# Attention, dense layer and routed experts in one kernel: the routed rows of 34 tiles transposed by two-byte transfers, narrower weight splits, and result tables spread over tiles

### What is the reference?

```python
scores = scale * np.matmul(q_c, k_c.transpose(0, 1, 2, 4, 3))      # chunks of 64
attn = softmax(scores); x = np.matmul(attn, v_c)                   # -> (2304, 512)
h = x @ w_in; g = h * np.clip(h + 3.0, 0.0, 6.0) / 6.0             # d_ff 2048
x = g @ w_out
noisy = x @ w_gate + np.log1p(np.exp(x @ w_noise)) * noise         # 8 experts
top2, top2_w = the two largest and their softmax
for e in range(E):                                                 # d_ff 1024
    for k in range(2):
        mask = top2[:, k] == e
        h = np.maximum(x[mask] @ w1[e], 0.0)
        out[mask] += top2_w[mask, k, None] * (h @ w2[e])
```

### What was edited?

Tiles 6 to 39 get their rows transposed as the hidden rows are: VectorE copies `xg` as two-byte halves (`halve_rows`), one transposing transfer of the SyncE queue turns them, ScalarE merges them into `xT` (`merge_rows`) and makes the high part from it (`rows_high`), VectorE the low part (`rows_low`). This is done two tiles ahead; in the queue the transfer for the rows of g+2 stands ahead of the two for the hidden rows of g. TensorE's loop loses its transpose. GpSimd splits the experts' weights in steps of 256 columns; half of expert 1 is loaded and split earlier. Of the gathers of the lower results two are under way at once. The last part of the gate, the places of the results and the rows of the results move to other places in VectorE's order.

```diff
@@ -179,7 +181,10 @@
...
         flips = place("flips", [P, 6, T], F32)
+        x_halves = place("x_halves", [P, 2 * DM], U16)
         assert at[0] <= X1T_AT
+        xT_halves = place("xT_halves", [P, 2 * KD, P], U16, X1_AT + 3 * DM * 4 + 2 * half_bytes)
+        xT = place("xT", [P, KD, P], F32, ZERO_AT)
         past = place("past", [P, 2 * T, E - 1], F32, big_at)
@@ -285,9 +294,11 @@
...
         SCATTERS = 2 * TB * 16
+        FIRST_X = EARLY + 3
         LAST = 3
...
         WARM_LONG, WARM_SHORT = 16, 8
+        AHEAD = 4
         CLEAR = (G - 1) // (T - TB - 1)
@@ -380,10 +391,11 @@
...
             load_expert(0)
+            load_expert(1, range(2))
             early = [sp.value_load(early_row[0:1, g:g + 1], min_val=0, max_val=ROWS - P) for g in range(EARLY)]
...
             sp.dma_start(xg[:, :], xs[bass.ds(early[0], P), :]).then_inc(xg_loaded, 16)
-            load_expert(1)
+            load_expert(1, range(2, 4))
             for g in range(1, EARLY):
@@ -402,11 +414,32 @@
...
+            def turn_rows(g, first=False):
+                sp.wait_ge(x_halved, g - FIRST_X + 1)
+                sp.sem_inc(wait_carrier, 1)
+                if not first:
+                    sp.wait_ge(x_merged, g - FIRST_X)
+                sp.sem_inc(wait_carrier, 1)
+                sp.dma_start_transpose(out=xT_halves[:], in_=x_halves[:]).then_inc(x_turned, 16)
...
                 turn_half(EARLY, s, first=True)
-            with sp.Fori(EARLY + 1, GL - 1) as g:
+            for s in range(2):
+                turn_half(EARLY + 1, s)
+            turn_rows(FIRST_X, first=True)
+            for s in range(2):
+                turn_half(FIRST_X - 1, s)
+            turn_rows(FIRST_X + 1)
+            for s in range(2):
+                turn_half(FIRST_X, s)
+            turn_rows(FIRST_X + 2)
+            with sp.Fori(FIRST_X + 1, GL - 2) as g:
+                turn_rows(g + 2)
                 for s in range(2):
                     turn_half(g, s)
+            for s in range(2):
+                turn_half(GL - 2, s)
@@ -468,22 +501,29 @@
...
-            def split_expert(p):
-                for c in range(8):
-                    piece = slice((p % 2) * SLOT + c * SUB, (p % 2) * SLOT + (c + 1) * SUB)
-                    raw = EXraw[:, c * SUB:(c + 1) * SUB]
+            def split_expert(p, parts=range(8)):
+                for c in parts:
+                    at_w = (p % 2) * SLOT
                     if c % 2 == 0 and p == 1:
...
                         pool.wait_ge(ex_fetched[c // 2], 16 * (p - 1))
-                    nc.gpsimd.tensor_scalar(W[HI][:, piece], raw, 1.0, 0.0, ALU.mult, ALU.add).then_inc(ex_hi, 1)
-                    pool.wait_ge(ex_hi, 8 * (p - 1) + c + 1)
-                    nc.gpsimd.tensor_tensor(W[LO][:, piece], raw, W[HI][:, piece].bitcast(F32), ALU.subtract).then_inc(ex_taken, 1)
+                    if p == 1:
+                        pool.wait_ge(g2_done, NF * (NB - 1) + NF // 2 + c + 1)
+                    for part in narrow(c * SUB):
+                        piece = slice(at_w + part.start, at_w + part.stop)
+                        nc.gpsimd.tensor_scalar(W[HI][:, piece], EXraw[:, part], 1.0, 0.0, ALU.mult, ALU.add).then_inc(ex_hi, 1)
+                    pool.wait_ge(ex_hi, SUB // NARROW * (8 * (p - 1) + c + 1))
+                    for part in narrow(c * SUB):
+                        piece = slice(at_w + part.start, at_w + part.stop)
+                        nc.gpsimd.tensor_tensor(W[LO][:, piece], EXraw[:, part], W[HI][:, piece].bitcast(F32),
+                                                ALU.subtract).then_inc(ex_taken, 1)
                     if c % 2 == 1 and p + 1 < E:
-                        pool.wait_ge(ex_taken, 8 * (p - 1) + c + 1)
+                        pool.wait_ge(ex_taken, SUB // NARROW * (8 * (p - 1) + c + 1))
                         load_expert(p + 1, c // 2)
-                pool.wait_ge(ex_taken, 8 * p)
-                pool.sem_inc(ex_ready, 1)
+                if parts[-1] == 7:
+                    pool.wait_ge(ex_taken, SUB // NARROW * 8 * p)
+                    pool.sem_inc(ex_ready, 1)
@@ -496,17 +536,15 @@
...
-            for c in range(6):
-                split_first(c)
-            scatter(NB - 2, 0)
-            for c in range(6, 8):
+            for c in range(8):
                 split_first(c)
...
             pool.sem_inc(ex_ready, 1)
+            scatter(NB - 2, 0)
+            split_expert(1, range(AHEAD))
             scatter(NB - 1, 1, last=True)
-            pool.wait_ge(g2_done, NF * NB)
-            pool.wait_ge(tab_ready, 1)
-            split_expert(1)
+            pool.wait_ge(places_ready, 1)
+            split_expert(1, range(AHEAD, 8))
             for p in range(2, E):
@@ -525,9 +563,12 @@
...
             for t in range(T):
-                gather(t, 0, y_lo[t][:, :], lo_got)
+                if t >= ABREAST:
+                    pool.wait_ge(lo_got[t % ABREAST], 16 * (t // ABREAST))
+                gather(t, 0, y_lo[t][:, :], lo_got[t % ABREAST])
             pool.wait_ge(wmix_ready, 2)
-            pool.wait_ge(lo_got, 16 * T)
+            for r in range(ABREAST):
+                pool.wait_ge(lo_got[r], 16 * T // ABREAST)
             for t in range(T):
@@ -677,11 +718,11 @@
...
             store_y(1)
+            xg_high(3, more=False)
             act.wait_ge(padded[2], 16)
-            xg_high(3)
-            for p in range(3, E):
-                act.wait_ge(padded[p], 16)
+            load_rows(4)
             hidden_high(2)
@@ -707,14 +748,65 @@
...
                 halve(g, first)
+                if first:
+                    for p in range(3, E):
+                        act.wait_ge(padded[p], 16)
                 xg_high(g + 1)
...
+            def next_rows(g):
+                act.wait_ge(x_halved, g - FIRST_X)
+                act.sem_inc(wait_carrier, 1)
+                load_rows(g)
+            def merge_rows(g):
+                act.wait_ge(x_turned, 16 * (g - FIRST_X + 1))
+                act.wait_ge(xgh_ready, g)
+                act.wait_ge(xgl_ready, g)
+                nc.scalar.copy(xT[:].rearrange("p n c -> p (n c)").bitcast(U16).rearrange("p (x w) -> p w x", w=2),
+                               xT_halves[:].rearrange("p (w n) c -> p w (n c)", w=2)).then_inc(x_merged, 1)
+            def rows_high(g):
+                act.wait_ge(x_merged, g - FIRST_X + 1)
+                act.wait_ge(eh_ready, g)
+                nc.scalar.copy(xg_part[HI][:], xT[:]).then_inc(xgh_ready, 1)
             turned_tile(EARLY, first=True)
-            with act.Fori(EARLY + 1, GL - 1) as g:
-                turned_tile(g)
+            turned_tile(EARLY + 1)
...
+            with act.Fori(FIRST_X + 1, GL - 2) as g:
+                halve(g)
+                next_rows(g + 3)
+                rows_high(g + 1)
+                merge(g)
+                merge_rows(g + 2)
+                turned_high(g)
+                store_y(g - 1)
+            halve(GL - 2)
+            rows_high(GL - 1)
+            merge(GL - 2)
+            turned_high(GL - 2)
+            store_y(GL - 3)
@@ -1030,18 +1122,28 @@
...
                 step(nc.vector.scalar_tensor_tensor(out=v[7], in0=v[6], scalar=float(P), in1=firstrow, op0=ALU.mult, op1=ALU.subtract))
-                step(nc.vector.tensor_tensor(v[8][:, 0:E - 1], v[7][:, 1:E], v[7][:, 0:E - 1], ALU.subtract))
-            def result_rows():
+                nc.vector.tensor_tensor(v[8][:, 0:E - 1], v[7][:, 1:E], v[7][:, 0:E - 1], ALU.subtract).then_inc(places_ready, 1)
+            def result_rows(part):
...
                 fl = [flips[:, n] for n in range(6)]
+                if part == 0:
+                    dve.wait_ge(places_ready, 1)
+                    rows_shifted(pair, flat)
+                else:
+                    rows_flipped(fl)
+            def rows_shifted(pair, flat):
...
+            def rows_flipped(fl):
@@ -1075,6 +1177,8 @@
...
             tile_tables()
+            gate(NB - 1, 4, 6)
+            result_places()
             take_y(1)
@@ -1109,13 +1213,49 @@
...
             turned_tile(EARLY, first=True)
-            gate(NB - 1, 4, 6)
-            result_places()
+            result_rows(0)
             turned_tile(EARLY + 1)
-            result_rows()
+            result_rows(1)
+            def halve_rows(g, first=False):
+                dve.wait_ge(xg_loaded, 16 * (g + 1))
+                if not first:
+                    dve.wait_ge(x_turned, 16 * (g - FIRST_X))
+                nc.vector.tensor_copy(x_halves[:].rearrange("p (w c) -> p w c", w=2),
+                                      xg[:].bitcast(U16).rearrange("p (c w) -> p w c", w=2)).then_inc(x_halved, 1)
+            def rows_low(g):
+                dve.wait_ge(xgh_ready, g + 1)
+                nc.vector.tensor_tensor(xg_part[LO][:], xT[:], xg_part[HI][:].bitcast(F32), ALU.subtract).then_inc(xgl_ready, 1)
...
+            with dve.Fori(FIRST_X + 1, GL - 2) as g:
+                halve_rows(g + 2)
```

(80 more changed lines are left out.)

### What did one profiled run look like?

How to read it: one execution, slowest core, us unless ns; L and a number is a source line. 1 busy time by engine, 2 the same in 40 slices (tenths; PEclk the granted TensorE clock), 3 DMA queues, 4 the chain that set the end, 5 groups by cost and what they waited for, 6 DMA issues and landing times.

```text
span 1030.5 us, 18260 instructions
## 1 busy us (share of the span) xinstructions
PE 994.6 (97%) x5883; PEld 840.1 (82%) x5884; DVE 477.9 (46%) x830; ACT 341.8 (33%) x483; POOL 444.1 (43%) x425
## 2 busy tenths in 40 slices
PE   6999999999999999999987899999999999999897
PEld 6888888988988988988865788787887877888686
DVE  5453354354345345462637544556344553642224
ACT  2333433333333343332321233233333333332222
POOL 6993001001000100665283844828275572907764
PEclk9999999999999999999998999999999999999899
DMA  8822132133041120506364673646757465439439
GB/s 325 319 81 63 31 93 103 47 99 105 22 122 67 60 62 1 225 4 242 120 197 142 145 191 95 191 132 173 178 143 189 132 158 138 101 81 203 124 101 329
DMA packets 119834, 137.37 MB, mean 133 GB/s; under 512 B 80352, under 2 KB 80480, under 8 KB 119776
## 3 DMA queue, kind: packets, MB, share of 16 engines
q1 hardware_dynamic: 95536, 70.79, 25.0%
q0 software_dynamic: 12288, 44.05, 12.9%
q10 hardware_dynamic: 11952, 21.76, 6.9%
HBM read 77.07 MB, written 40.63 MB: 114 GB/s over the span
## 4 chain that ended last, share of the span: by engine, by line
PE 90%; DVE 4%; DMA 2%; issue 1%; ACT 1%; ACTq 0%; POOL 0%; DVEq 0%; SPq 0%
PE ps L1192 22%; PE ps L1324 22%; PE ps L1205 20%; PE ps L1219 12%; PE ps L1223 6%; PE ps L1260 2%; PE ps L1241 1%; DMA hT_halves<-h_halves 1%; PE ps L1161 1%; PE ps L1140 1%; PE ps L1148 1%; PE ps L1235 1%; PE ps L1169 0%; DVE hT_part L1101 0%; DMA routed_x<-x,slot_blk 0%
## 5 line engine op out<-in xcount | busy, mean ns | idle before, releaser
L1324 PE MATMUL ps<-W,hT_part 128*128 (+1 forms) x1032 | 255.6, 403 | 11.0 <-issue 6.3
L1192 PE MATMUL ps<-W,xg_part 128*128 (+1 forms) x1032 | 251.9, 399 | 7.9 <-DVE xg_part L893 7.9
L1192 PEld LDWEIGHTS ps<-W,xg_part 128*128 128x128 f32 x1032 | 195.2, 190 | 56.0 <-issue 8.6
L1324 PEld LDWEIGHTS ps<-W,hT_part 128*128 128x128 f32 x1032 | 194.3, 192 | 56.4 <-issue 13.3
L1205 PE MATMUL ps<-x_part,W 128*128 128x384 f32 x1152 | 224.9, 344 | 2.6 <-issue 2.1
L1205 PEld LDWEIGHTS ps<-x_part,W 128*128 128x128 f32 x1152 | 200.9, 189 | 7.8 <-issue 3.2
L445 POOL DMA_INDIRECT routed_x<-x,slot_blk x36 | 36.1, 1003 | 342.8 <-DVE slot_blk L868 246.8
L1219 PE MATMUL ps<-W,g_part 128*128 128x512 f32 x576 | 149.9, 395 | 0.0
L481 POOL TENSOR_TENSOR W<-EXraw,W 128x1024 fp32r<-128x1024 f32 x56 | 139.9, 2499 | 4.7
L479 POOL TENSOR_SCALAR W<-EXraw 128x1024 fp32r<-128x1024 f32 x56 | 71.8, 1282 | 121.0 <-PE ps L1324 117.7
L880 DVE SCALAR_TENSOR_TENSOR g<-relu,ps 128x384 f32<-128x384 f32 x96 | 53.2, 554 | 150.1 <-ACT relu L559 150.0
(11 more groups left out here) (183 smaller groups left out, 777.8 us busy)
## 6 DMA issues: line engine op xcount, KB each, us to landing
EXraw<-in_w POOLq DMA_DIRECT2D x24, 1024.0 KB, 5.8
QKV<-qkv SPq DMA_DIRECT2D x15, 768.0 KB, 5.6
routed_y<-y_sb ACTq DMA_DIRECT2D x43, 256.0 KB, 2.0
routed_y<-zero_tile SPq DMA_DIRECT2D x14, 768.0 KB, 7.3
xg<-routed_x ACTq DMA_DIRECT2D x40, 256.0 KB, 3.0
Wraw<-w_moe SPq DMA_DIRECT2D x16, 512.0 KB, 8.8
EXraw<-in_w SPq DMA_DIRECT2D x8, 1024.0 KB, 8.6
out<-y_lo SPq DMA_DIRECT2D x18, 256.0 KB, 4.6
```

Source lines behind the costliest of these rows:

```text
L1192: last = nc.tensor.matmul(dst, a(ha), b(hb), start=(i == 0), stop=(i == n - 1))
L1324: last = nc.tensor.matmul(ps[:, 4, :], hT_part[hh][:, n, :], W[hw][:, weights(slot, W1W + n * DM, DM)], start=(n == 0 and k == 0), stop=(n ...
```

### How long did it take before?

| | before |
|---|---|
| time, median of 3 | 1027.98 us (1023.98 to 1034.73) |
| the profiled execution | 1032.29 us, its span 1030.5 us |
| TensorE busy / idle in the span | 994.6 us (97%) / 36 us |
| VectorE, ScalarE, GpSimd busy | 477.9, 341.8, 444.1 us |
| granted TensorE clock, mean | 0.988 |
| transposes of routed rows on TensorE | 172 matmuls, 25.8 us |
| transposing transfers, from issue to landing, min/median/max | 3.0/3.7/10.5 us |
| VectorE's L1101 (low part of the hidden rows), mean of one | 1.96 us |
| GpSimd, high part of the weights: 1024 columns (L479), 256 columns (L493), mean of one | 1.28, 0.43 us |
| stretch 600 to 900 us: busy share of the DMA engines | 0.53 to 0.65 |

### What was expected?

The prediction took TensorE to set the pace in the expert stage. Of 15 us off its path it kept 8, plus 10 from idle time: 1028 - 8 - 10 = 1010 us, 994 to 1034 in 8 of 10 cases.

### Did it help?

Slower: a run takes 2.7% more time than it did.

| | before | after |
|---|---|---|
| median, 10 runs each | 1025.33 us (1022.56 to 1034.73) | 1053.78 us (1049.36 to 1060.24) |
| ratio after / before | | 1.027, interval 1.023 to 1.031 |
| span of the profiled execution | 1030.5 us | 1055.3 us |
| TensorE busy / idle in it | 994.6 / 36 us | 987.9 / 67 us |
| last matmuls of TensorE end at | 1027.4 us | 1044.4 us |

The kernel became 2.7% slower. TensorE has less to do, and waits 31 us more. In this document a median is that of all executions, while a ratio leaves out the slow ones (over 1.5% above the fastest of the same kernel), of which two of the experiments had several.

The account below looks back on a forecast made before the run.

Parts of the forecast that it names:

- The transposes leave TensorE: Expert stage: taking the input transpose off TensorE for 34 tiles removes 34 x 0.44 = 15 us from the path.
- GpSimd's split of an expert: Expert weight splits on GpSimd: 256-column steps take an expert from 38 to about 46 us, against four tiles' 45 us.
- The shorter steps hold VectorE up less: GpSimd's 256-column steps hold up VectorE's copies less, paying back part of the loss; no separate size given.
- The hidden path: Three transfers in one queue: second hidden half 1 to 2 us later, ScalarE up to 1 us more; slack about 1.
- The way to the other side: Three queued transfers: hidden path cycles in 12.5 us per tile, not 11.8; +24 less 10, 1042 us; slower 0.14.
- 10 us back from the first turned tiles and the gathers: TensorE's idle outside the steady tiles, 7.9 us before up and 6.3 + 3.3 before down products: 10 us expected back.

### Why was the prediction wrong?

Forecast was 1010 us, about 15 us less; measured were 1053.8 us, 28 us more than the kernel before. The main cause is that the change made two chains off TensorE longer than TensorE's own time per tile, either of which, left in place alone, keeps a loss of about 3%: GpSimd's split of the weights in 256-column steps, and the path of the hidden rows, with the routed rows' transfer, copy and merge placed in front of its steps. In the changed kernel the first sets the pace: the split took 51 us where TensorE has 45 us of work. With only the steps put back to 1024 columns the time was 3.3% above the kernel before, with only the order put right 3.0%, with both 0.8% (interval 0.5 to 1.2%). A smaller part is the end of the kernel, which GpSimd's gathers of the results set.

**The transposes leave TensorE: 15 us off its path.** Right for TensorE: a tile in which nothing waits takes 5.60 + 5.59 = 11.19 us instead of 11.62. With both causes undone, its last matmuls ended 9 us earlier than in the kernel before, in a profiled execution that was the fastest of its kernel. In the changed kernel none of it shortened the time, since TensorE only waits longer for GpSimd.

**GpSimd's split of an expert: 46 us against 45 us for four tiles, taken as a tie.** This is the first of two steps that failed, and the one that set the time. The split took 51 us (694.00 to 745.06 us in the trace). The prediction took the steps' durations from the first expert's split, which overlaps the dense layer; among the experts, beside VectorE's added copies, the two kinds of step took 0.56 and 0.82 us in the mean instead of 0.43 and 0.78. And it read a chain longer than its window as a small loss. What is over the window is paid in full at every expert, 4.4 to 5.3 us of waiting, and the 24 matmuls behind the wait took 8.1 to 8.6 instead of 5.60 us, at a mean granted clock of 0.93 to 0.97 between 600 and 900 us. Over the four experts that is 19.4 + 10.9 = 30 us. Less the 15 us of the transposes it is about what the traces show, TensorE's last matmuls ending 17 us later than before. An expert of five tiles took 65.2 us in the mean, one of the kernel before 59.1. The other 8 of the 25 us by which the profiled span grew lie behind TensorE's last matmuls.

In the kernel before, whose tiles leave 46.5 us, the same steps took 47 us and cost nothing (ratio 1.001): a chain off the critical path became critical because it grew by 13 us from 38 and because its window shrank. Of the 13 us, 9 come with the narrow steps alone and 4 more in the changed kernel, where the two kinds of step took 0.06 and 0.05 us longer in the mean; that VectorE's added copies cause this fits, but was not tried by itself.

**The shorter steps hold VectorE up less, which pays part of it back.** Right in kind: the low part of the hidden rows fell from 2.04 to 1.33 us in the mean between 600 and 900 us, where an undisturbed one takes 1.23. The Trainium skill, "SBUF — State Buffer", section "SBUF: two separate sides", says that VectorE and GpSimd share one pair of ports, which whichever starts first keeps for its whole instruction; of VectorE this holds, among others, for an operation with two inputs in SBUF, as this one has, against a GpSimd operation that reads SBUF. The traces agree: between 600 and 900 us the longest low part beside 1024-column steps took 3.46 us, 2.2 us over the undisturbed one, and beside 256-column steps 1.80 us, 0.6 us over it. But it pays nothing to a path that GpSimd itself limits; the hidden path profits and GpSimd's becomes longer.

**The hidden path: the second half lands 1 to 2 us later, ScalarE up to 1 us more, against 1 us of slack.** This is the second step that failed. The parts were named, but added as a delay and not followed round as a loop. VectorE copies the rows right after the previous tile's low part; the rows' transfer waits for this copy; the two hidden transfers queue behind it; ScalarE merges the rows before it makes the high part, which the next low part needs. With 1024-column steps this loop took 13 us per tile in the mean between 600 and 900 us, single turns over 15, and TensorE waited 36 us for hidden rows. With the same work behind the hidden rows' it waited 13 us. That the place counts and not only the load on the DMA engines is shown by a transfer that nothing needs, added to the kernel before: 1.8% slower ahead of the two, 0.2% (interval -0.3 to +0.7%) behind them. How much of the rest is the copy's and how much the merge's place was not tried apart.

**The way to the other side: a cycle of about 12.5 us per tile, 1042 us.** Its mechanism was real, a loop through the queue, and its size too small: with 1024-column steps, where nothing hides it, the kernel took 1062.2 against 1033.4 us on that chip, 29 us more, where this sum had 14. It was hidden in the changed kernel behind GpSimd's larger one. Slower deserved more than the chance of 0.14 it was given: by the prediction's own numbers two chains stood about a microsecond or two over what the new tile time allows, and an error upwards in either is paid at every tile or expert.

**10 us back from the first turned tiles and the gathers.** None came. TensorE's waits between 508 and 600 us were 12.9 us before and 13.6 after: the wait of 5.7 us for the tables became one of 6.0 us for the first rows that go through the new path. With two gathers of the lower results under way at once TensorE still waited 4.0 us for hidden rows there (3.3 before). But from the first of them to the scaling of the results it took 45 us instead of 29, so GpSimd's last gathers came later and the span ended 10.9 us behind TensorE's last matmuls instead of 3.1. The limit taken away gave no better time, neither in the changed kernel (1.028 against 1.027) nor in the one with both causes undone (1.008 in both): what the end wins, one tile loses by a wait of 10 to 12 us.

What is still open: with 1024-column steps and the order put right the kernel was 8 us slower than the one before in the median, although its TensorE path was 9 us shorter in the profiled execution. Its last 11 us belong to GpSimd's chain of gathers and scaling; an order in which neither this nor the transfers suffer was not tried. The profiled execution was also its fastest, 5 us under the median, so what its other executions lose is not shown. The earlier half of expert 1 and VectorE's new order were not undone by themselves.

### What carries over to other kernels?

When work is taken from the engine that sets the pace, first list every chain beside it with its period per tile or per weight set, in durations from the stage itself, and compare with the new, shorter period; a chain within a few per cent of it is likely to be the next limit. A queue that runs in order is part of such a loop: put a transfer for a later tile behind the ones that the next product needs, and likewise its copies and merges on each engine. If a change has several parts, undo them together as well as singly, since with two limits each single undoing shows no gain. And compare the profiled execution with the median of its kernel before reading a difference of a few microseconds from two traces.

### What did the runs show of the hardware?

- A transposing transfer of 128 x 1024 two-byte elements was issued by the SyncE queue in 1.23 us at least. From issue to landing, those of the hidden halves took 3.0 us at least and 3.3 to 4.0 us in the middle, in every kernel here.
- With the rows' transfer ahead of them the middle issue of the hidden halves took 1.35 to 1.45 us and the longest 3.7 to 4.4 us, with the unneeded transfer ahead 1.24 and 6.1 us; with the third transfer behind, the middle one was 1.23 us again and the longest 2.3 to 4.4 us. A long issue needs no third transfer: the kernel before, with two per tile, had one of 3.7 us, and none over 1.4 us with the weight splits in 256 columns. What holds an issue was not tried.
- While GpSimd had up to 18 indirect gathers under way, the slowest transfer of a hidden half landed after 10.5 to 17.4 us in seven kernels. In the four kernels with two gathers at a time the slowest of the whole run took 10.0, 8.7, 8.4 and 8.2 us.
- A GpSimd step over 1024 columns took 1.04 and 2.34 us at least (copy and subtract); over 256 columns 0.39 and 0.72, so four narrow ones take 1.56 and 2.88. In the mean between 600 and 900 us the narrow ones took 0.50 and 0.77 us in the kernel before, and 0.56 and 0.82 us in the changed one.
- After TensorE had waited 5.25 us, its granted clock was 0.50 for the next 4 us, and 24 matmuls took 8.34 us instead of 5.60.
